# The hand-over from an expert stage to the dense stage behind it: two token tiles weighed on GpSimd, a weight chunk's split placed earlier

### Which function is being tuned?

```python
x = attention(q, k, v, mem_k, mem_v)              # 4 x 768 tokens, 8 heads of 64, chunks of 32 -> (3072, 512)
logits = x @ w_gate + log1p(exp(x @ w_noise)) * noise
top2, weights = two best of 8 experts, softmax of the two
y = sum over the two: weight * (relu(x @ w1[e]) @ w2[e])      # F = 1024
h = max(max(y @ u1, y @ u2), y @ u3)      # 512 -> 768, three products, elementwise maximum
out = h @ u_out                         # 768 -> 512
```

### What does the change do?

GpSimd weighs tile 1 too, after it has issued the gathers of tiles 2 and 3. VectorE splits the chunk ahead of the weighing of tiles 2 and 3, which it keeps. The idle transposes become 40 and stand between the transposes of tiles 0 and 1. The counts of stores and the gate weights are computed at the start of the expert stage, the counts in three instructions in place of twelve; GpSimd loads them from one tile.

```diff
 # GpSimd
-            a, b = ga_first[0], gb_first[0]
-            pool.wait_ge(g_landed[0], 32)
-            pool.tensor_scalar(b, b, wt[:, 1, 0:1], None, ALU.mult).then_inc(ab_weighed, 1)
-            pool.tensor_scalar(a, a, wt[:, 0, 0:1], None, ALU.mult).then_inc(ab_weighed, 1)
-            pool.wait_ge(ab_weighed, 2)
-            pool.tensor_tensor(a, a, b, ALU.add).then_inc(x2_first, 1)
+            def weigh_first(u):
+                a, b = ga_first[u], gb_first[u]
+                pool.wait_ge(g_landed[u], 32)
+                pool.tensor_scalar(b, b, wt[:, 1, u:u + 1], None, ALU.mult).then_inc(ab_weighed, 1)
+                pool.tensor_scalar(a, a, wt[:, 0, u:u + 1], None, ALU.mult).then_inc(ab_weighed, 1)
+                pool.wait_ge(ab_weighed, 2 * u + 2)
+                pool.tensor_tensor(a, a, b, ALU.add).then_inc(x2_first, 1)
+
+            weigh_first(0)
             gather_first_rows(2)
             gather_first_rows(3)
+            weigh_first(1)
...
 # VectorE, start of the expert stage
             h_join(1)
+
+            step(tt(pairs_i[:, 0:2], small[:, 5, 0:2].unsqueeze(2).to_broadcast([P, 2, 2]),
+                    seg[:, 0, 0:2].unsqueeze(1).to_broadcast([P, 2, 2]), ALU.add))
+            step(ts(pairs_i[:, 2:4], pairs_i[:, 0:2], 1, None, ALU.arith_shift_right))
+            ts(stores_i[:], pairs_i[:, 2:4], 4, None, ALU.logical_shift_left).then_inc(r_stores, 1)
+            dve.wait_ge(r_a2, 1)
+            step(ts(m_s[:, 6], m_s[:, 5], 1.0, 1e-9, ALU.add, ALU.add))
+            step(dve.reciprocal(wt[:, 0], m_s[:, 6]))
+            tt(wt[:, 1], wt[:, 0], m_s[:, 5], ALU.mult).then_inc(wt_ready, 1)
             with dve.Fori(0, (T - 5) // 2) as i:
...
-            for r, (count, to) in enumerate(((small[:, 5, 0:1], nfirst_i), (ntiles_i[:], nstored_i))):
-                for j in range(2):
-                    pair = pairs_i[:, 2 * r + j]
-                    step(ts(pair[:, 0:1], count, float(1 - j), None, ALU.add))
-                    step(ts(pair[:, 1:2], pair[:, 0:1], 1, None, ALU.arith_shift_right))
-                    ts(to[:, j:j + 1], pair[:, 1:2], 4, None, ALU.logical_shift_left).then_inc(r_stores, 1)
-            dve.wait_ge(r_a2, 1)
-            step(ts(m_s[:, 6], m_s[:, 5], 1.0, 1e-9, ALU.add, ALU.add))
-            step(dve.reciprocal(wt[:, 0], m_s[:, 6]))
-            tt(wt[:, 1], wt[:, 0], m_s[:, 5], ALU.mult).then_inc(wt_ready, 1)
...
 # VectorE, start of the last stage
-            combine_first(1)
             x2T_low(0, 0, 0, True)
             x2T_low(0, 1, 0, True)
-            combine_first(2)
             dve.wait_ge(l1_done, T)
             split_rest(POOL_CH, POOL_CH + 1)
+            combine_first(2)
             combine_first(3)
...
 # TensorE
-                for n in range(half):
-                    x2_t(0, n, first=True)
-                keep_warm(W_ps[:, 0, 0:P], 28)
+                x2_t(0, 0, first=True)
+                keep_warm(W_ps[:, 0, 0:P], 40)
+                x2_t(0, 1, first=True)
                 pe.wait_ge(w_split, POOL_CH)
```

More of the change, by code:

```diff
@@ L120, in build @@
         ntiles_i = sb("ntiles_i", [P, 1], I32)
-        nstored_i = sb("nstored_i", [P, 2], I32)
-        nfirst_i = sb("nfirst_i", [P, 2], I32)
+        stores_i = sb("stores_i", [P, 2, 2], I32)
         wready_i = sb("wready_i", [P, T], I32)
@@ L548, in _, with stored @@
             pool.wait_ge(y_filled, 16)
-            pool.wait_ge(r_stores, 4)
+            pool.wait_ge(r_stores, 1)
             pool.wait_ge(wt_ready, 1)
-            def stored(counts, lowest):
+            def stored(row, lowest):
                 for j in range(2):
-                    n = pool.value_load(counts[0:1, j:j + 1], min_val=lowest, max_val=16 * (T // 2 + 1))
+                    n = pool.value_load(stores_i[0:1, row, 1 - j:2 - j], min_val=lowest, max_val=16 * (T // 2 + 1))
                     pool.wait_ge(y_stored[j], n)
                     apart()
-            stored(nfirst_i, 16 * (NE // 2 - 1))
+            stored(0, 16 * (NE // 2 - 1))
             def gather_first_rows(u):
@@ L577, in _ @@
             pool.wait_ge(xTL_ready, T)
-            stored(nstored_i, 16 * (NE // 2))
+            stored(1, 16 * (NE // 2))
             def gather2(u, r, j):
@@ L1006, in _ @@
             step(dve.tensor_copy(ntiles_i[:], small[:, 1, NE - 1:NE]))
+            step(dve.tensor_copy(small[:, 5, 1:2], small[:, 1, NE - 1:NE]))
             ts(free_i[:, 1:, EP // 2:], small[:, 1, 0:NE - 1].unsqueeze(2).to_broadcast([P, NE - 1, EP // 2]), 1.0,
@@ L1084, in combine @@
                 dve.tensor_scalar(b, b, wt[:, 1, bass.ds(u, 1)], None, ALU.mult).then_inc(gb_scaled, 1)
-                dve.wait_ge(gb_scaled, u)
+                dve.wait_ge(gb_scaled, u - 1)
                 dve.scalar_tensor_tensor(out=a, in0=a, scalar=wt[:, 0, bass.ds(u, 1)], in1=b,
@@ L1355, in x2_t @@
                 u = GT * g + n
-                if first and n == 0:
-                    pe.wait_ge(x2_first, 1)
+                if first and n < 2:
+                    pe.wait_ge(x2_first, n + 1)
                 else:
-                    pe.wait_ge(x2_ready, u)
+                    pe.wait_ge(x2_ready, u - 1)
                 if not first:
```

### What did one profiled run look like?

How to read it: one execution, slowest core, us unless ns; L and a number is a source line. 1 busy time by engine, 2 the same in 40 slices (tenths; PEclk the granted TensorE clock), 3 DMA queues, 4 the chain that set the end, 5 groups by cost and what they waited for, 6 DMA issues and landing times.

```text
span 1174.2 us, 22135 instructions
## 1 busy us (share of the span) xinstructions
PE 1123.1 (96%) x6693; PEld 939.7 (80%) x6694; DVE 589.9 (50%) x697; ACT 383.2 (33%) x533; POOL 413.6 (35%) x400
## 2 busy tenths in 40 slices
PE   7986979999999999999999999499999999999998
PEld 6875958888888888888888888398888888888887
DVE  5877837466475655745647455533632323132120
ACT  3766124334343442442434343211111112111111
POOL 5431165536373372563636546422110202010000
PEclk9998789999999999999999999799999999999999
DMA  9896267958688586675877869521111102110001
GB/s 335 279 345 240 72 162 218 209 142 214 157 197 196 139 202 169 164 205 125 206 175 197 184 150 205 143 73 54 54 46 45 54 36 54 54 37 18 18 9 63
DMA packets 217205, 165.72 MB, mean 141 GB/s; under 512 B 178528, under 2 KB 180192, under 8 KB 217120
## 3 DMA queue, kind: packets, MB, share of 16 engines
q1 hardware_dynamic: 191440, 86.56, 29.1%
q0 software_dynamic: 18032, 62.66, 19.5%
q10 hardware_dynamic: 7680, 15.73, 3.6%
HBM read 95.19 MB, written 28.31 MB: 105 GB/s over the span
## 4 chain that ended last, share of the span: by engine, by line
PE 81%; DMA 3%; DVE 1%; issue 1%; POOL 1%; ACT 0%; ACTq 0%; SPq 0%; POOLq 0%; DVEq 0%
PE A_ps L1284 8%; PE A_ps L1286 8%; PE A_ps L1285 8%; PE H_ps L1284 8%; PE H_ps L1285 8%; PE H_ps L1286 8%; PE Y_ps L1284 8%; PE Y_ps L1285 8%; PE Y_ps L1286 8%; DMA hTp<-hp 3%; PE X_ps L1285 1%; PE X_ps L1286 1%; PE C_ps L1285 1%; PE C_ps L1286 1%; PE C_ps L1284 1%; PE X_ps L1284 1%
## 5 line engine op out<-in xcount | busy, mean ns | idle before, releaser
L496 POOL TENSOR_TENSOR wL<-raw,wH 128x1024 f32 (+1 forms) x68 | 174.4, 2565 | 120.1 <-ACT wH L720 113.0
L1031 DVE COPY hc<-hTp 128x2048 uint16<-128x2048 uint16 x55 | 110.7, 2012 | 138.0 <-DMA hTp<-hp 138.0
L1284 PE MATMUL A_ps<-x2TH,wH 128*128 128x512 f32 (+1 forms) x456 | 174.9, 383 | 1.4 <-DVE x2TL L1092 1.4
L1284 PE MATMUL H_ps<-wH,xTH 128*128 (+1 forms) x424 | 167.7, 395 | 7.9 <-DVE xTL L1019 4.2
L1286 PE MATMUL A_ps<-x2TH,wL 128*128 128x512 f32 (+1 forms) x456 | 172.7, 379 | 0.0
L1285 PE MATMUL A_ps<-x2TL,wH 128*128 128x512 f32 (+1 forms) x456 | 172.6, 379 | 0.0
L1284 PE MATMUL Y_ps<-wH,hTH 128*128 x424 | 165.9, 391 | 5.8 <-issue 5.8
L1286 PE MATMUL H_ps<-wH,xTL 128*128 (+1 forms) x424 | 166.4, 392 | 0.0
L1285 PE MATMUL H_ps<-wL,xTH 128*128 (+1 forms) x424 | 166.3, 392 | 0.0
L1286 PE MATMUL Y_ps<-wH,hTL 128*128 x424 | 165.6, 391 | 0.0
L1285 PE MATMUL Y_ps<-wL,hTH 128*128 x424 | 165.5, 390 | 0.0
(11 more groups left out here) (212 smaller groups left out, 1626.5 us busy)
## 6 DMA issues: line engine op xcount, KB each, us to landing
raw<-weights POOLq DMA_DIRECT2D x68, 512.0 KB, 4.5
y_rows<-ys ACTq DMA_DIRECT2D x53, 256.0 KB, 2.3
vS<-vW SPq DMA_DIRECT2D x24, 520.0 KB, 5.2
qs<-qT SPq DMA_DIRECT2D x24, 256.0 KB, 6.1
out<-raw SPq DMA_DIRECT2D x24, 256.0 KB, 2.0
kB<-kW SPq DMA_DIRECT2D x12, 446.0 KB, 6.4
x_rows<-x_front SPq DMA_DIRECT2D x16, 256.0 KB, 5.0
raw<-weights SPq DMA_DIRECT2D x8, 512.0 KB, 4.0
```

What stands on the lines that cost most here:

```text
L496: pool.tensor_tensor(wL[:, bass.ds(at, CH)], raw[j][:], wH[:, bass.ds(at, CH)].bitcast(F32), ALU.subtract).then_inc(w_split, 1)
L1031: dve.tensor_copy(hc[:].bitcast(U16).rearrange("p k (c two) -> p two k c", two=2), hTp[:].rearrange("p (two k) c -> p two k c", two=2)).th ...
L1284: mm(out_, xH, wH_, start=first, stop=False)
```

### What were the times without the change?

| what | from the trace |
| --- | --- |
| TensorE busy | 1123.1 us (96%) |
| VectorE, ScalarE, GpSimd busy | 589.9, 383.2, 413.6 us |
| small VectorE instructions (stores' counts, weights) late in the expert stage | 724.02 to 727.29 us |
| H_ps work of TensorE ends (0.53 us of it after 724.0) | about 724.5 us |
| ScalarE's half of the copy hp<-H_ps | 724.91 us, 1.01 us long |
| GpSimd weighs tile 0, three instructions | 737.32 to 742.64 us |
| first x2TH copy on ScalarE, first two x2TL on VectorE | 758.90, 759.51, 761.08 us |
| VectorE splits the chunk, two instructions | 762.87 to 764.83 us |
| granted clock of TensorE, 755 to 765 us | 0.50 |

### What happened to the run time?

New time over old: 1.0199, so slower.

The changed kernel took 1200.6 us (median of four, 1198.42 to 1206.07) against 1177.61 us for the kernel before (four runs): a ratio of 1.0199, with a 95% interval of 1.0166 to 1.0232. It is 23 us slower. The profiled execution took 1198.89 us, its span is 1197.3 us.

What follows compares the result with a forecast made beforehand. TensorE was taken to bound the last stage almost without gaps: products starting 7.2 us earlier, less about 2 us for the lower clock, give a net 5 us and 1172.2 us, range 1169.0 to 1175.5.

Steps and rivals of the forecast that it cites:

- the sum: Start of the last stage: first products 7.2 us earlier, less about 2 us for the lower clock, net gain 5 us.
- the first products of the last stage would start 7.2 us earlier: On TensorE: products start near 758.4 us, not 765.60 us, with the idle transposes moved into the wait.
- the one from the moved small instructions to the end of VectorE's expert work: Before the copy at 727.21 us: moving them gains about 2.5 us on three transposes; expert work ends near 755.5 us.
- the second tile ready: GpSimd, free at 748.72 us after its last gather, weighs it in 5.3 us, until about 754 us, ahead of VectorE.
- ScalarE's and VectorE's splits: Splits of the two tiles before the last stage's products: some 2.9 us after the expert work, as before.
- the lower clock: TensorE, nearly idle some 8 us before, runs the first 3 to 5 us of products slower, losing about 2 us.
- the rival that I named for a slower kernel: Moved instructions (about 2 us) miss idle time at 178.78 us; transfers and lower clock eat the rest: 1179.5 us; slower 0.04.

### Why was the prediction wrong?

I forecast 1172.2 us, 5 us faster; measured were 1200.6 us, 23 us slower.

**The main cause is a line that the sum had no term for.** The change declares one tile of 16 bytes for the stores' counts in place of two of 8. Each such tile occupies 32 bytes of a partition, so all tiles behind it moved down by 32 bytes, and the weights' tiles ahead of it did not. In the changed kernel every product of 512 columns that reads one operand from the weights' tiles and one from a moved tile started on average 233.3 ns after the one before it, and not 226.7 ns. There are 424 x 6 = 2,544 of them in the expert stage (two products of 424 blocks, each as three) and 1,224 + 192 = 1,416 in the last (its first products, and the second ones of every other group, whose h lies outside the weights' tiles): 3,960 x 6.6 ns = 26 us. Three runs show it. With 32 unused bytes declared behind the new tile, which puts all others back, the changed kernel took 1176.43 us. With the two old tiles made one and nothing else done, the kernel before took 1202.7 us against 1177.27. And with the tiles of the expert stage alone moved by 32 bytes it took 1193.87 us, 16.6 us more, where 2,544 x 6.6 ns are 16.8 us.

**It is the distance of the two operands that counts.** In the kernel before, the operands of all these products stand a multiple of 512 bytes apart. Moving one of them by 32, 64 or 128 bytes against the other cost 21 to 25 us each time (1198 to 1203 us); moving both by 32 bytes left the step at 226.7 ns in every product. Products whose two operands both lie in the weights' tiles kept about 227 ns in every kernel where they follow each other. Where one stands between products that read a moved tile (21 times in the last stage), it took 231 ns in the changed kernel and 226 ns in the kernel before. So the neighbours of a product seem to count too; the traces do not tell its own two operands from what is read beside it for the next one. Whether and how the engine's two reads hinder each other is not shown, nor whether 256 bytes would do. The Trainium skill's page "TensorE: Matmul & The Clock Gate" (section "Step-by-step: what each phase is for") says that loading the next weights takes no read bandwidth from the running product. A cost of 6.6 ns that hangs on the operands' places alone is hard to square with that, though no run here watches the two reads by themselves; the measured step decides.

**That the first products of the last stage would start 7.2 us earlier was too much even with the tiles in their places.** In the trace of the changed kernel with the 32 unused bytes they start at 763.06 us, 2.5 us before the 765.60 of the kernel before. The step of the sum that failed here is the one from the moved small instructions to the end of VectorE's expert work: I carried 2.5 us through the last three transposes by DMA as if their lengths were fixed. The chain that ended last, in that kernel, with VectorE's copies (hp) and the transposes behind them (hTp<-hp; start and length in us):

```profile
726.27 1.24 DVE hp L1030
...
727.67 8.48 DMA hTp<-hp
...
737.40 1.24 DVE hp L1030
...
738.79 8.56 DMA hTp<-hp
...
748.60 1.22 DVE hp L1030
...
749.98 6.30 DMA hTp<-hp
```

and of the kernel before, from the copy at 727.21 us on:

```profile
728.59 8.80 DMA hTp<-hp
...
740.43 4.90 DMA hTp<-hp
...
747.96 6.32 DMA hTp<-hp
```

The first copy started 0.42 us after the start of the last product that it waits for (725.85 us), where it had been 3.07 us in the kernel before (724.14 us): 2.65 us were won there (forecast: 2.5). The second transpose then took 8.56 us and not 4.90, and VectorE's expert work ended at 759.96 us, 2.0 us later than before and not 2.5 us earlier. The other traces show that these lengths scatter: a single one of the last three transposes took from 4.9 to 17.6 us, and the three together 20.0 to 22.5 us in the four kernels with the hand-over as before the change and 22.7 to 31.2 us in the four with the new one. The longer sums belong to the new hand-over, but 22.5 and 22.7 us lie close, and what lengthens a transpose was not isolated.

**The rest of the hand-over was sized well.** GpSimd had the second tile ready at 754.09 us (forecast: 754), in part by luck: its last gather ended 0.8 us later than forecast (749.49 us) and the weighing took 4.56 us and not 5.3. ScalarE's and VectorE's splits took 3.1 us behind the expert work (forecast: 2.9). The first products ran at the lower clock (granted 0.50, that is 1.2 GHz), after TensorE had stood idle for 8.3 us, as the TensorE windows of that kernel show:

```profile
755.00:760.00 5.00, 0.00 (x0) 0.00 (x0) 2.53 (x2) 1.06 (x1) 0.00 (x0) 0.63 0.18 30
760.00:765.00 5.00, 1.94 (x9) 1.97 (x10) 3.34 (x5) 1.07 (x2) 0.00 (x0) 0.50 0.00 0
765.00:770.00 5.00, 5.00 (x38) 5.00 (x38) 2.08 (x4) 0.37 (x1) 0.15 (x1) 0.84 0.36 105
```

The first 36 products took 6.3 us and not the 4.75 us of the kernel before, a loss of 1.5 us (forecast: 2). Of the 2.5 us that they started earlier 1.0 us remained, which is what the spans differ by (1173.1 against 1174.2 us), and the ten runs of that kernel do not tell it from nothing: a ratio of 0.9992 to the kernel before, interval 0.996 to 1.0024.

**Of the rival that I named for a slower kernel, one half did not happen.** It was that the moved instructions do not fit and delay the first tiles; they fitted into the idle time at the start of the expert stage, and 2.00 us of it were left. Its other half, that the last transposes and the lower clock eat the gain, did happen: with the tiles in their places 1.0 us was left of the 5 us forecast.

### What carries over to other kernels?

Before costing a change's instructions, go through what it declares: in a kernel that TensorE bounds, as this one, a small tile added, merged or dropped moves every tile behind it, and 32 bytes cost 2% here. Keep the tiles that feed TensorE at fixed distances (in this kernel multiples of 512 bytes are fast), with filler behind small tiles, and compare the step from product to product in a stretch without waits first: if it has changed at the same granted clock, no wait explains the loss. And do not carry a gain through a chain of transfers by DMA as if their lengths stayed: one of 4.9 us became one of 8.6 us here, and one of 14.7 us in another trace held TensorE up for 4.3 us.

### What did the runs show of the hardware that I had not expected?

- The step between products of 512 columns depends on the distance of the two operands in a partition: 226.7 ns at multiples of 512 bytes, 233.3 ns at 32 bytes off in either direction, 228 to 233 ns at 64 and about 233 ns at 128. The granted clock was 1.00 in all these stretches. Products that read only tiles not moved against each other kept their step, but for those that stand between slower ones.
- The products of 256 columns with which the last stage starts did not slow down: at the full clock they started 120 ns apart in the kernel before and 118 ns in the changed one.
- A transpose by DMA of the same size took from 4.9 to 17.6 us in the last tiles of the expert stage, over eight traces.
- Small tiles of 4 to 16 bytes each occupied 32 bytes of a partition in the compiled program.
